# Constants built on VectorE and TensorE, another order of first loads, and gate logits between the later units of the first block

**Profile.** The page is one execution under the profiler, slowest core; times in us unless marked ns, Lnnn a source line. Parts: engine busy times, 40 slices in busy tenths (PEclk is TensorE's granted clock), DMA queues, the critical chain, the costliest instruction groups (busy, mean ns, idle before and its releaser), DMA issues.

```text
span 2105.7 us, 31551 instructions
## 1 busy us (share of the span) xinstructions
PE 2034.8 (97%) x12598; PEld 1210.9 (58%) x12598; DVE 1013.2 (48%) x1598; ACT 687.0 (33%) x1354; POOL 185.2 (9%) x194
## 2 busy tenths in 40 slices
PE   6999999999999999999999999999999999499998
PEld 5788755555555555555555555555555565377765
DVE  5888755544444444434444444344444434444343
ACT  3566443332322333323333333232233322122221
POOL 1563400000000000000000000000000000111110
PEclk9999989999999999999999999999999999699999
DMA  6323111123122112212211221221122221831600
GB/s 194 67 62 66 56 41 41 40 90 110 41 80 81 40 41 80 103 58 81 82 40 41 80 81 48 102 91 41 41 81 80 80 101 41 339 131 44 261 31 8
DMA packets 93103, 169.38 MB, mean 80 GB/s; under 512 B 60438, under 2 KB 60566, under 8 KB 89760
## 3 DMA queue, kind: packets, MB, share of 16 engines
q1 hardware_dynamic: 88960, 157.92, 21.3%
q0 software_dynamic: 4000, 9.45, 1.3%
HBM read 126.19 MB, written 44.83 MB: 81 GB/s over the span
## 4 chain that ended last, share of the span: by engine, by line
PE 93%; DMA 2%; DVE 2%; issue 1%; POOL 1%; SPq 0%; ACT 0%; POOLq 0%; DVEq 0%
PE ps L645 35%; PE ps L662 35%; PE ps L828 6%; PE ps L812 4%; PE ps L594 3%; PE ps L607 3%; PE ps L814 2%; DMA arena<-split_weights 2%; PE ps L573 2%; PE ps L582 1%; PE ps L560 1%; PE ps L702 1%; PE ps L785 0%; DVE vmp L1143 0%; DMA arena<-in_v_dram 0%
## 5 line engine op out<-in xcount | busy, mean ns | idle before, releaser
L645 PE MATMUL ps<-arena 128*128 128x384 f16 x4608 | 775.8, 327 | 0.5 <-issue 0.5
L662 PE MATMUL ps<-arena 128*128 128x512 f16 x3456 | 769.4, 379 | 0.0
L645 PEld LDWEIGHTS ps<-arena 128*128 128x128 f16 x4608 | 451.4, 98 | 313.9 <-issue 3.1
L662 PEld LDWEIGHTS ps<-arena 128*128 128x128 f16 x3456 | 338.2, 98 | 391.2
L923 ACT ACTIVATE arena<-ps 128x384 f32<-128x384 f32 x384 | 188.5, 491 | 1035.1 <-PE ps L645 1022.1
L1187 DVE TENSOR_TENSOR arena<-arena 128x384 f16<-128x384 f32 x384 | 214.0, 557 | 322.5 <-ACT arena L927 321.5
L1242 DVE SCALAR_TENSOR_TENSOR arena<-ps,wt,arena 128x512 f32<-128x512 f32 x126 | 94.6, 750 | 435.1 <-PE ps L662 434.9
L927 ACT ACTIVATE arena<-ps 128x384 f16<-128x384 f32 x384 | 186.0, 484 | 0.0
L1094 DVE TENSOR_REDUCE wg<-arena 128x1 f32<-128x1024 f32 x128 | 154.9, 1211 | 28.7 <-DMA arena<-in_moe_w_dram 28.6
L1110 DVE SCALAR_TENSOR_TENSOR arena<-arena,wsc 128x1024 f16<-128x1024 f32 x124 | 158.4, 1278 | 1.2 <-ACT arena L897 1.1
L812 PE MATMUL ps<-arena 128*128 128x256 f16 x800 | 138.8, 278 | 5.3 <-DMA arena<-split_weights 3.4
(11 more groups left out here) (200 smaller groups left out, 1179.6 us busy)
## 6 DMA issues: line engine op xcount, KB each, us to landing
arena<-in_moe_w_dram SPq DMA_DIRECT2D x32, 2048.0 KB, 9.6
split_weights<-arena SPq DMA_DIRECT2D x16, 2048.0 KB, 7.4
arena<-split_weights SPq DMA_DIRECT2D x8, 4096.0 KB, 13.6
arena<-in_q_dram SPq DMA_DIRECT2D x16, 288.0 KB, 3.6
arena<-in_k_dram SPq DMA_DIRECT2D x16, 288.0 KB, 4.0
arena<-in_v_dram SPq DMA_DIRECT2D x1, 4608.0 KB, 19.4
x_rows<-arena SPq DMA_DIRECT2D x18, 256.0 KB, 3.9
arena<-in_v_dram SPq DMA_DIRECT2D x32, 128.0 KB, 2.4
```

Of the source, the lines that this page charges most:

```text
L645: last = pe.matmul(o, ring[:, slot, sw, FF * c + 128 * j:FF * c + 128 * j + 128], xT[:, sx, c, BLK * blk:BLK * blk + BLK], start=(n == 0), ...
L662: last = pe.matmul(ps[:, Y_PS + tt, :], hbuf[:, blk % 2, sh, f, 128 * tt:128 * tt + 128], ring[:, slot, 2 + sw, D * f:D * f + D], start=(n ...
```

**Starting point.**

| what | value |
|---|---|
| time, median of 3 runs | 2106.59 us (2103.76 to 2109.4) |
| the profiled execution's own time, and its span | 2107.58 us, 2105.7 us |
| TensorE (PE) busy | 2034.8 us, 97% |
| VectorE (DVE) busy | 1013.2 us, 48% |
| ScalarE (ACT) busy | 687.0 us, 33% |
| GpSimd (POOL) busy | 185.2 us, 9% |
| L645, units of the hidden layer: 4608 matmuls | 775.8 us busy, so 168 ns for each |
| chain that ended last, share of PE | 93% |

**Task.**

```python
def phi(x):
    proj = x @ w_phi                                   # (64, 128)
    proj = proj - max(abs(proj), axis=-1)
    return concat([exp(proj), exp(-proj)])
q_p, k_p = phi(q), phi(k)
kv, z = einsum(k_p, v), sum(k_p, axis=seq)
x = (q_p @ kv) / (q_p @ z + 1e-06)                     # to (2304, 512)
# dense mixture: P = exp(x @ w_gate - max), 8 rounds of row and column scaling
x = sum over e of P[:, e] * (relu(x @ w1[e]) @ w2[e])
# second mixture: one expert for each row
xn, en = x / (|x| + 1e-06), emb / (|emb| + 1e-06)
idx = argmax(xn @ en.T / tau)
out = softmax value at idx * (relu(x @ w1b[idx]) @ w2b[idx])
```

**Change tried.** The identity and the triangle matrix are no longer made by GpSimd's iota and compares. VectorE builds a row 0 to 127 by doubling, TensorE turns its first row into a column with a matmul of one row, and VectorE compares the two. VectorE, not GpSimd, clears and fills `vone`. The load of all of v (`vall`, 4.6 MB) is issued after the value tiles' first loads instead of before them. TensorE computes units 4 to 7 of the first block before the embedding's transposes, with five tiles of gate logits after each of the first three and three after the last; before, all logits came first, then the transposes, then the units.

```diff
--- before.py
+++ after.py
@@ -142,8 +142,7 @@
 
 
         ident = sb("ident", [128, 128], f32)
-        ones = sb("ones", [128, 128], f32)
-        upper = sb("upper", [128, 128], f32)
+        pcol = sb("pcol", [128, 1], f32)
         iota = sb("iota", [128, 128], f32)
         ones_b = sb("ones_b", [128, 128], bf16)
         upper_b = sb("upper_b", [128, 128], bf16)
@@ -244,6 +243,8 @@
         sk_all = sem("sk_all")
         sk_exp = sem("sk_exp")
 
+        ramp_chain, row_ready, rows_up = sem("ramp_chain"), sem("row_ready"), sem("rows_up")
+        ident_done, vone_done = sem("ident_done"), sem("vone_done")
         emb_chain, emb_sqrt = sem("emb_chain"), sem("emb_sqrt")
         embT_done, embT_ready, eps_done = sem("embT_done"), sem("embT_ready"), sem("eps_done")
 
@@ -354,10 +355,10 @@
             sp.dma_start(gate_raw[:, :, :], w_gate.rearrange("(c p) e -> p c e", p=128)).then_inc(small_in, 16)
             sp.dma_start(emb_sb[:, :], emb).then_inc(small_in, 16)
             sp.dma_start(tau_sb[:, :], tau.partition_broadcast(128)).then_inc(small_in, 16)
-            sp.dma_start(vall, vall_v).then_inc(vall_in, 16)
-            sp.wait_ge(pool_chain, 5)
+            sp.wait_ge(vone_done, 5)
             load_v(0, 0)
             load_v(1, 1)
+            sp.dma_start(vall, vall_v).then_inc(vall_in, 16)
 
             def later_pairs(i, u):
                 sp.wait_ge(turned, GP * (i - 1))
@@ -427,24 +428,11 @@
                 ins.then_inc(consts, 1)
                 pool.wait_ge(consts, n_k[0])
 
-            const(pool.iota(upper[:, :], pattern=[[1, 128]], base=0, channel_multiplier=-1,
-                            allow_small_or_imprecise_dtypes=True))
-            const(pool.tensor_scalar(ident[:, :], upper[:, :], 0.0, None, ALU.is_equal))
-            c(pool.memset(vone.rearrange("p u t c -> p (u t c)"), 0.0))
-            c(pool.memset(vone[:, :, 0:MID, DH:2 * DH], 1.0))
-            c(pool.memset(vone[:, :, MID + 2:RT + 1, 0:DH], 1.0))
-            c(pool.memset(vone[0:64, :, MID, DH:2 * DH], 1.0))
-            c(pool.memset(vone[64:128, :, MID + 1, 0:DH], 1.0))
-            c(pool.memset(ones[:, :], 1.0))
-            const(pool.tensor_scalar(upper[:, :], upper[:, :], 0.0, None, ALU.is_gt))
-            const(pool.iota(iota[:, :], pattern=[[1, 128]], base=0, channel_multiplier=0,
-                            allow_small_or_imprecise_dtypes=True))
+            const(pool.memset(ones_b[:, :], 1.0))
             const(pool.iota(entry[:, :, 0], pattern=[[1, NT]], base=1, channel_multiplier=0,
                             allow_small_or_imprecise_dtypes=True))
             const(pool.iota(entry[:, :, 1], pattern=[[0, NT]], base=0, channel_multiplier=1,
                             allow_small_or_imprecise_dtypes=True))
-            const(pool.tensor_copy(ones_b[:, :], ones[:, :]))
-            const(pool.tensor_copy(upper_b[:, :], upper[:, :]))
             const(pool.memset(tiles_of[:, :, :], 0.0))
 
             def across(dst, src, op, ready, value, done):
@@ -547,7 +535,9 @@
 
         @block.tensor
         def _(pe):
-            pe.wait_ge(consts, 2)
+            pe.wait_ge(row_ready, 1)
+            pe.matmul(ps[:, 7, 0:1], iota[0:1, :], iota[0:1, 1:2], start=True, stop=True).then_inc(rows_up, 1)
+            pe.wait_ge(ident_done, 1)
 
             def turn(c, par, g):
 
@@ -729,7 +719,8 @@
                                 if j in MEET:
                                     rows_copied(blk, j)
                             if end and j == 4:
-                                pe.wait_ge(consts, 8)
+                                pe.wait_ge(consts, 4)
+                                pe.wait_ge(ident_done, 2)
                                 prefix(0, EARLY, 1)
                             if end and j == 5:
                                 turn_rows(EARLY, EARLY)
@@ -745,23 +736,23 @@
             for j in range(4):
                 hidden(0, 0, 0, j, 0)
 
-            pe.wait_ge(xsplit_done, PAIRS)
-            pe.wait_ge(gate_cut, 1)
-            for j in range(NT):
-                n = 0
-                for sx, sw in ((0, 0), (0, 1), (1, 0)):
-                    for c in range(KC):
-                        last = pe.matmul(LG_PS[:, j, :], xT[:, sx, c, 128 * j:128 * j + 128], gate_w[:, sw, c, :],
-                                         start=(n == 0), stop=(n == 3 * KC - 1))
-                        n += 1
+            for j in range(4, FC):
+                hidden(0, 0, 0, j, 0)
+                if j == 4:
+                    pe.wait_ge(xsplit_done, PAIRS)
+                    pe.wait_ge(gate_cut, 1)
+                for t in range(5 * (j - 4), min(5 * (j - 3), NT)):
+                    n = 0
+                    for sx, sw in ((0, 0), (0, 1), (1, 0)):
+                        for c in range(KC):
+                            last = pe.matmul(LG_PS[:, t, :], xT[:, sx, c, 128 * t:128 * t + 128], gate_w[:, sw, c, :],
+                                             start=(n == 0), stop=(n == 3 * KC - 1))
+                            n += 1
             last.then_inc(lg_done, 1)
             pe.wait_ge(emb_chain, 5)
             for c in range(KC):
                 last = pe.transpose(ps[:, 7, 256 + E * c:256 + E * c + E], emb_sb[:, 128 * c:128 * c + 128], ident[0:E, 0:E])
             last.then_inc(embT_done, 1)
-
-            for j in range(4, FC):
-                hidden(0, 0, 0, j, 0)
             experts(pe, dense)
 
             turn_rows(NT - 1, NT - 1)
@@ -1164,6 +1155,22 @@
 
 
             dve.memset(eps[:, :], 1e-6).then_inc(eps_done, 1)
+            link(ramp_chain, dve.memset(iota[:, 0:1], 0.0))
+            for k in range(7):
+                step = dve.tensor_scalar(iota[:, 2 ** k:2 ** (k + 1)], iota[:, 0:2 ** k], float(2 ** k), None, ALU.add)
+                if k < 6:
+                    link(ramp_chain, step)
+                else:
+                    step.then_inc(row_ready, 1)
+            link(vone_done, dve.memset(vone.rearrange("p u t c -> p (u t c)"), 0.0))
+            dve.wait_ge(rows_up, 1)
+            link(ramp_chain, dve.tensor_copy(pcol[:, :], ps[:, 7, 0:1]))
+            dve.tensor_scalar(ident[:, :], iota[:, :], pcol[:, 0:1], None, ALU.is_equal).then_inc(ident_done, 1)
+            dve.tensor_scalar(upper_b[:, :], iota[:, :], pcol[:, 0:1], None, ALU.is_gt).then_inc(ident_done, 1)
+            link(vone_done, dve.memset(vone[:, :, 0:MID, DH:2 * DH], 1.0))
+            link(vone_done, dve.memset(vone[:, :, MID + 2:RT + 1, 0:DH], 1.0))
+            link(vone_done, dve.memset(vone[0:64, :, MID, DH:2 * DH], 1.0))
+            link(vone_done, dve.memset(vone[64:128, :, MID + 1, 0:DH], 1.0))
             pairs(dve, attention)
             for g in range(GP):
                 invert(PAIRS - 2, g, 0)
@@ -1251,7 +1258,7 @@
             def one_hot(j0, j1):
                 k = j1 - j0
                 if j0 == 0:
-                    dve.wait_ge(consts, 9)
+                    dve.wait_ge(consts, 4)
                     rl(dve.tensor_scalar(re[:, 0, :], iota[:, 0:E], -1.0, float(E), ALU.mult, ALU.add))
                 dve.wait_ge(f_lg, j1)
                 lg, mx, top = LG_PS[:, j0:j1, :], rs[:, 5, j0:j1], rs[:, 12, j0:j1]
```

**Effect.** The edit hardly moved the run time (-0.33%).

| | kernel before | changed kernel |
|---|---|---|
| time, median of 8 runs each | 2106.89 us (2103.76 to 2109.4) | 2100.64 us (2096.48 to 2102.16) |
| ratio, with 95% interval | 1 | 0.9967 (0.9958 to 0.9975) |
| profiled execution: time, span | 2107.58, 2105.7 us | 2100.28, 2098.5 us |
| ScalarE's first copy behind attention | 262.10 us | 257.85 us |
| from that copy to the first output tile of the first expert | 23.88 us | 19.90 us |

What follows compares the result with a forecast made beforehand. TensorE was taken to bound nearly the whole span, with almost nothing delaying it from 61 us on. 2106.6 us less 3.2 for the start and 3.2 for the handover gave 2100.2 us, range 2096.5 to 2104.5.

Steps and rivals of the forecast that it cites:

- the sum: Whole kernel: 2106.6 us less 3.2 for the start and 3.2 for the handover, giving 2100.2 us.
- Start: Kernel's beginning, up to TensorE's first products with the values: 3.2 us counted as won in all.
- the order of the loads: Start: value tiles' last issues, held 9.64 us behind the 4.6 MB load, now go first, removing TensorE's 2.11 us idle.
- the identity: Start: made some microseconds earlier, not worth its own size, since VectorE's next work waits until 16.16 us for small loads.
- the wait: Start: TensorE's 2.11 us idle before its first long work, waiting for the value tiles until 28.54 us; claimed to go.
- small loads that land earlier: Start: small loads, no longer sharing with the large load, might land 1 to 2 us earlier, and that gain counts too.
- Handover: Attention to experts: units moved ahead fill TensorE's 3.75 us wait for the embedding's norm; net 2.9, counted 3.2 us.
- the new wait of unit 4 for ScalarE's copy: Handover: the first unit moved ahead waits for ScalarE's copy, 262.97 against 262.13 us, a loss of 0.84 us.
- The rest is clock: Handover: the 72 matmuls' slow start, 1.75 us, moves rather than goes; denser work may save a little of it.
- The feared case: Handover: narrow logits between units keep TensorE's clock low through first output, costing about 12 us, giving 2112; slower: chance 0.05.

**Why the prediction was right.**

The change makes the kernel 6.25 us faster (ratio 0.9967, 0.9958 to 0.9975) because two waits on the path to the first expert go away, and TensorE, busy nearly without a gap behind them, hands most of the lead to the end. In the profiled executions attention ended at 257.85 us instead of 262.10 (4.25 us), and the first expert's first output tile followed 19.90 us after that instead of 23.88 (3.98 us). The forecast was 2100.2 us, with 3.2 us from each; measured 2100.64. The mechanism was right; that the sum came so close is partly luck, since the profiles show 8.2 us won by the first output tile where 6.4 were forecast, and behind it a loss that was not forecast.

**Start: the order of the loads, as forecast.** The claim was that the value tiles came late because their last issues stood 9.64 us behind the load of 4.6 MB. With that one line moved in the kernel before, the first value products started at 25.77 us instead of 28.54 and attention ended at 258.13; with the line put back into the changed kernel they started at 29.76 and attention ended at 263.29. Over all traces attention ended at 257.6 to 260.2 us with the load behind the value tiles (seven) and at 262.1 to 263.4 with it in front (three). The Trainium skill, page DMA: Bandwidth & Descriptors, section "Queues, rings and completion order", says that each DMA engine consumes the descriptors of a ring in order. The traces agree: behind the large load the last tile loads' issues were held for 9.64 us and TensorE waited for them until 28.54 us, in front of it they were held for 1.48 us and it did not wait.

**Start: the identity is worth nothing there, as forecast.** TensorE's first transpose came 3.8 us earlier, and VectorE still waited until 16.11 us for the small loads (16.16 before). The changed kernel with GpSimd's old identity and clears ended attention at 257.55 us beside 257.85, and took 2099.02 us beside 2100.02. Two other pairs that differ in the identity and clears alone leaned the other way (2101.56 against 2104.22 us, 2102.34 against 2104.55), with attention ending at most 0.1 us earlier. So a gain of a microsecond or two elsewhere isn't ruled out. About one of them shows in the traces, with its cause open: the second mixture's first tile waited 7.1 to 8.1 us for gathered rows with the new identity and 8.5 to 9.9 with the old.

**Start: one term held by luck.** The forecast gave 2.1 us for the wait and 1.1 for small loads that land earlier. These landed at the same time, so that term is zero. In its place the 40 matmuls of the first value products took 5.14 us instead of 7.32. TensorE came to them straight from other work and not from an idle 2.11 us, and that goes with their speed in every trace: 6.51 to 7.32 us in the three with such a wait ahead, 4.63 to 6.05 in the eleven without. That is 2.2 us which the sum did not have; the start was 1 us larger than forecast. The 23 us that followed passed on the lead but for 0.3 us, since VectorE, busy 23.1 of 23.5 us before and 23.4 of 24 after, sets the pace there with the same work.

**Handover: right in kind, 0.8 us too small.** The forecast was that units moved ahead fill TensorE's wait for the embedding's norm. The filled wait of 3.75 us, less the new wait of unit 4 for ScalarE's copy, 0.92 us from 257.85 to 258.77 (forecast 0.84), gives 2.8 us. The rest is clock: the units and the two behind them took 3.52 + 3 x 1.97 + 4.01 = 13.4 us in the chain of waits instead of 13.8, the logits 5.4 instead of 5.9, the transposes 0.34 instead of 0.59, together 1.1 us where the forecast had 0.3. The granted clock over 263 to 270 us was 0.50 before and 1.00 after. The new order of the handover alone, on the kernel before, shortened the same stretch from 23.88 to 19.81 us. With the idle stretch ahead of unit 4 filled by thrown-away matmuls, that unit took 2.12 us instead of 3.52, so the idle time was what lowered the clock.

**The feared case did not come in the changed kernel, and in part elsewhere.** Narrow logit matmuls between the units were to keep the clock low and cost about 12 us, a price that the prediction did not work out. In both traces of the changed kernel the first unit took 3.3 to 3.5 us and the second 2.11, so the clock had risen by then. But two kernels with the same handover and another start, the loads reordered or most of VectorE's search left out, ran the second unit slowly too (3.75 and 3.84 us, granted clock 0.58 and 0.51 up to there), and the tile came 21.14 and 22.20 us behind the copy instead of 19.90. So the low clock can outlast the first logits, at a cost of 1.2 to 2.3 us and not 12; what decides it is not shown. With all logits in front the clock did stay low behind them for a while, yet the tile came 19.18 us after the copy, not later than with interleaving (19.70). So filling the wait is the cause, and interleaving is not. Narrow matmuls cost 27 ns each at the lower level and 25 ns at the higher. The Trainium skill, page TensorE: Matmul & The Clock Gate, section "Wait — 56ns, not 53.3ns?", gives about 25 ns as the least distance between the starts of two matmuls however narrow. The traces agree.

**What the sum lacked at the end.** 8.2 us were won by 278 us, and 7.2 arrived in the profile. In the last dense block 40 matmuls took 1.65 us more, at a granted clock of 0.81. The same dip was in 6 of the 11 profiled executions with the units ahead of the embedding's transposes (the first profile among them), and in none of 3 with the old order. That is too few to say whether it comes from the change or by chance; it stays open. It fits that the new order of the handover alone moved the time by only 2.25 us where its stretch shrank by 4.1. Behind the dip 0.55 us came back, from a wait for gathered rows of 7.79 us instead of 8.88, less small losses.

**What to carry to other kernels.**

- Ask of an earlier start what the next engine waits for: an identity 3.8 us earlier only lengthened a wait for a small load queued behind 2 MB. (With the small loads ahead of it VectorE's next unit started at 12.73 us instead of 17.34.) Issue by when data is wanted, and a large load that is wanted late goes behind the small ones.
- When an engine waits in a chain that ends elsewhere, move any ready work into the wait. Work whose speed hardly depends on the clock is best put where the clock is low: with all narrow matmuls first, the handover took 19.1 to 19.2 us in each of three traces, interleaved 19.7 to 22.2.
- Once a queue is mended, price the next bound at once: leaving out seven eighths of one search on VectorE ended attention 9.3 us sooner (ratio to the kernel before 0.9901, against 0.9967 for the change alone), more than the whole change.

**What the runs showed of the hardware that was not expected.**

- The granted clock read 1.00 in the first 60 us of the kernel before, yet the same 40 matmuls (L594) took 7.32 us at 28.5 us and 4.63 us at 48.9 us. Early in a program the durations tell what that column does not.
- One kernel's runs spread over 6 us. With the new handover alone they go with the mean granted clock of the run: those at 0.986 took 2104.6 to 2108.3 us and those at 0.988 or 0.989 took 2100.7 to 2104.1. In the kernel before they do not: its runs at 0.986 alone took 2103.7 to 2110.0 us. Differences of 2 us between medians needed the traces to be read at all.
- The same 60 logits behind a half-speed first unit were followed by a full-speed unit (2.11 us) in five traces and by a half-speed one (3.75 and 3.84 us) in two, with the same code there and the same idle 3.4 us ahead.
